# Attention on one core: the mask of the exponentials divided between VectorE and GpSimd

### What is the reference?

```python
scores = scale * np.matmul(q, k.transpose(0, 1, 3, 2))        # q, k, v: (4, 8, 576, 64), f32
kth = np.partition(scores, -top_k, axis=-1)[..., -top_k:-top_k + 1]   # top_k = 32
scores = np.where(scores >= kth, scores, -1000000000.0)
scores = scores - np.max(scores, axis=-1, keepdims=True)
attn = np.exp(scores)
attn = attn / (np.sum(attn, axis=-1, keepdims=True) + 1e-09)
return np.matmul(attn, v).astype(np.float32)
```

### What was edited?

In 64 tiles GpSimd masks the last 144 columns, in 32 tiles the last 72, in 48 none. It does so in two instructions, a comparison into the score tile and a product into the exponentials; VectorE masks the columns before them. The 32 tiles are those in which GpSimd also copies a piece of weights; in the 48 it scales or subtracts one. GpSimd issues `rest` of tile t + 1 ahead of the mask of tile t, and each piece of weights waits for tile t's threshold. Who waited for `kept` now waits for VectorE's and GpSimd's part.

```diff
+POOL_COLUMNS, FEW_COLUMNS = 144, 72
+        def pool_columns(t):
+            n = piece_at(t)
+            if n is None:
+                return POOL_COLUMNS
+            return FEW_COLUMNS if piece_part(n)[1] == (0 if n < 2 * PIECES else 1) else 0
+        def wait_kept(eng, t):
+            eng.wait_ge(kept, t + 1)
+            at_least(eng, pool_kept, shared_to[t + 1])
...
+            def mask_last(t, s):
+                cols = slice(S - pool_columns(t), S)
+                wait_all(pool, (picked, t + 1), (exped, t + 1))
+                pool.tensor_scalar(score[:, s % SB, cols], score[:, s % SB, cols], g["thr"][:, t:t + 1], None,
+                                   ALU.is_ge).then_inc(marked, 1)
+                pool.wait_ge(marked, shared_to[t] + 1)
+                pool.tensor_tensor(prob[:, s % PB, cols], prob[:, s % PB, cols], score[:, s % SB, cols],
+                                   ALU.mult).then_inc(pool_kept, 1)
+            rest(0, 0)
             for t in range(TILES):
-                rest(t, t % WRAP)
-                for first, at, count in ((0, WIN_AT, 2 * PIECES), (2 * PIECES, WOUT_AT, 3 * PIECES)):
-                    if at <= t < at + count:
-                        pool.wait_ge(picked, t)
-                        prepare(first + t - at)
+                if t + 1 < TILES:
+                    rest(t + 1, (t + 1) % WRAP)
+                if shares[t]:
+                    mask_last(t, t % WRAP)
+                if piece_at(t) is not None:
+                    pool.wait_ge(picked, t + 1)
+                    prepare(piece_at(t))
...
             def save_scores(t, s):
-                at_least(act, kept, t - SB + 1)
+                if t >= SB:
+                    wait_kept(act, t - SB)
...
+                    cols = slice(0, S - pool_columns(t))
                     wait_all(dve, (picked, t + 1), (exped, t + 1))
-                    dve.scalar_tensor_tensor(out=prob[:, s % PB, 0:S], in0=score[:, s % SB, :], scalar=g["thr"][:, t:t + 1],
-                                             in1=prob[:, s % PB, 0:S], op0=ALU.is_ge, op1=ALU.mult).then_inc(kept, 1)
+                    dve.scalar_tensor_tensor(out=prob[:, s % PB, cols], in0=score[:, s % SB, cols], scalar=g["thr"][:, t:t + 1],
+                                             in1=prob[:, s % PB, cols], op0=ALU.is_ge, op1=ALU.mult).then_inc(kept, 1)
...
             def turn(t, s):
-                pe.wait_ge(kept, t + 1)
+                wait_kept(pe, t)
```

More of the change, by code:

```diff
@@ L228, in attend_quick @@
         picked = sem("picked")
-        kept = sem("kept")
+        kept, marked, pool_kept = sem("kept"), sem("marked"), sem("pool_kept")
         exped = sem("exped")
@@ L234, in attend_quick, with piece_at, piece_part @@
         out_saved = sem("out_saved")
+        def piece_at(t):
+            if WIN_AT <= t < WIN_AT + 2 * PIECES:
+                return t - WIN_AT
+            if WOUT_AT <= t < WOUT_AT + 3 * PIECES:
+                return 2 * PIECES + t - WOUT_AT
+            return None
+        def piece_part(n):
+            return divmod(n, 2) if n < 2 * PIECES else divmod(n - 2 * PIECES, 3)
+        def pool_columns(t):
[3 more added lines that the diff above has]
+            return FEW_COLUMNS if piece_part(n)[1] == (0 if n < 2 * PIECES else 1) else 0
+        shares = [pool_columns(t) > 0 for t in range(TILES)]
+        shared_to = [sum(shares[:t]) for t in range(TILES + 1)]
+        def wait_kept(eng, t):
+            eng.wait_ge(kept, t + 1)
+            at_least(eng, pool_kept, shared_to[t + 1])
         block = ctx.enter_context(nc.Block())
@@ L312, in prepare @@
             def prepare(n):
-                k, part = divmod(n, 2) if n < 2 * PIECES else divmod(n - 2 * PIECES, 3)
+                k, part = piece_part(n)
                 at = slice(k * PIECE, (k + 1) * PIECE)
```

### What does the profiler show before the change?

One profiled execution on the slowest core, in us unless ns is written; L12 is line 12 of the kernel. 1 busy time (PEld: TensorE's weight loads), 2 busy tenths in 40 slices (PEclk: granted clock), 3 DMA queues, 4 the chain that ended last, 5 costly groups with the idle time before them and its releaser, 6 DMA issues. The chain is left out here.

```text
span 1073.1 us, 20908 instructions
## 1 busy us (share of the span) xinstructions
PE 920.9 (86%) x6119; PEld 789.7 (74%) x6119; DVE 743.0 (69%) x3272; ACT 560.1 (52%) x1305; POOL 349.6 (33%) x381
## 2 busy tenths in 40 slices
PE   5888888888888888886239999999999999999985
PEld 3767667767676667665138898989898888889874
DVE  5999999999999999996833625353443535253533
ACT  5899899998989899995121212221221214221211
POOL 4444455554446666652110011111111111441101
PEclk9999999999999999999569999999999999999997
DMA  3024222111422222100230010101000002200000
GB/s 108 24 61 139 61 61 61 49 45 39 129 61 61 62 60 61 26 14 4 103 112 9 15 43 11 32 10 32 20 22 20 22 27 93 98 32 24 10 10 9
DMA packets 45963, 50.38 MB, mean 47 GB/s; under 512 B 24369, under 2 KB 32561, under 8 KB 45874
## 3 DMA queue, kind: packets, MB, share of 16 engines
q1 hardware_dynamic: 42514, 38.06, 12.0%
q0 software_dynamic: 3360, 11.30, 3.2%
HBM read 76.99 MB, written 10.63 MB: 82 GB/s over the span
## 5 line engine op out<-in xcount | busy, mean ns | idle before, releaser
L294 POOL TENSOR_TENSOR rests<-score,side 128x576 f32<-128x576 f32 x144 | 203.2, 1412 | 217.3 <-ACT side L354 217.3
L554 PE MATMUL bank<-v_sb,prob_t 128*128 128x146 f32 (+1 forms) x1440 | 231.2, 297 | 0.0
L431 DVE MAX8 cand<-score 128x8 f32<-128x82 f32 (+1 forms) x1008 | 218.9, 234 | 0.0
L554 PEld LDWEIGHTS bank<-v_sb,prob_t 128*128 128x128 f32 (+1 forms) x1440 | 194.4, 190 | 21.3
L537 PE MATMUL bank<-ident,prob 128*128 128x128 f32 x720 | 114.3, 286 | 73.4 <-DVE prob L475 72.1
L537 PEld LDWEIGHTS bank<-ident,prob 128*128 128x128 f32 x720 | 78.4, 143 | 123.5 <-DVE prob L475 123.3
L354 ACT ACTIVATE side<-score,bounds 128x576 f32<-128x576 f32 x144 | 111.8, 776 | 30.2 <-DVE bounds L470 30.2
L475 DVE SCALAR_TENSOR_TENSOR prob<-score,bounds,prob 128x576 f32<-128x576 f32 x144 | 115.3, 801 | 0.2
L525 PE MATMUL bank<-k_sb,q_sb 64*128 64x288 f32 (+1 forms) x576 | 112.5, 434 | 3.0 <-ACT score L346 3.0
L365 ACT ACTIVATE prob<-score,neg_max 128x576 f32<-128x576 f32 x144 | 109.5, 760 | 0.3 <-ACT neg_max L360 0.2
L447 DVE MAX8 top<-rests 128x8 f32<-128x576 f32 x144 | 107.0, 743 | 0.9 <-POOL rests L294 0.9
(11 more groups left out here) (186 smaller groups left out, 1824.6 us busy)
## 6 DMA issues: line engine op xcount, KB each, us to landing
raw<-w SPq DMA_DIRECT2D x22, 2048.0 KB
vg_sb<-v_g SPq DMA_DIRECT2D x16, 328.0 KB, 3.7
q_sb<-q_t SPq DMA_DIRECT2D x16, 320.0 KB, 3.0
x_rows<-x_all SPq DMA_DIRECT2D x16, 292.0 KB
k_sb<-k_t SPq DMA_DIRECT2D x16, 288.0 KB, 3.4
v_sb<-v SPq DMA_DIRECT2D x32, 128.0 KB, 2.3
raw<-w_in SPq DMA_DIRECT2D x1, 2048.0 KB, 9.0
raw<-w_out SPq DMA_DIRECT2D x1, 2048.0 KB, 9.8
```

The lines of the kernel that those rows point to most:

```text
L294: pool.tensor_tensor(rests[:, s % 2, :], score[:, s % SB, :], side[:, s % 2, :], ALU.mult).then_inc(rested, 1)
L431: ins = dve.max(cand[:, sa % 2, 8 * n:8 * n + 8], score[:, sa % SB, CUTS[n]:CUTS[n + 1]])
L554: ins = pe.matmul(out_ps[s % 2], prob_t[0:k, s % 2, c, :], v_sb[s // NT][0:k, c, :], start=(c == 0), stop=(c == KC - 1))
```

### How fast was the old version?

| | |
|---|---|
| time, median of 3 runs | 1074.66 us (1074.33 to 1075.66) |
| profiled execution's own time | 1074.85 us |
| its span | 1073.1 us |
| 250 to 350 us: VectorE busy | 100.00 us, 567 instructions |
| the same stretch: ScalarE busy | 89.96 us |
| the same stretch: TensorE busy | 86.74 us |
| the same stretch: GpSimd busy | 49.22 us |
| granted TensorE clock there | 1.00 |

### What did the forecast say?

The prediction took VectorE to bound the attention. From 1074.66 us it subtracted 11.5 for the shorter masks and added 3.8 for hindrance and 0.5 for the last tile, giving 1067.5 us, with 1062 to 1083 in 8 cases of 10.

### What happened to the run time?

Change in run time: +0.49%.

The changed kernel takes 1080.53 us (1079.88 to 1081.13, 6 runs) against 1075.32 us (1074.33 to 1075.81, 6 runs) for the kernel before: 5.2 us longer, a ratio of 1.0049 with a 95% interval of 1.0036 to 1.0062.

A forecast was written before the change was run, and what follows sets the result against it.

The forecast's parts named there:

- VectorE bounds the attention: In the attention, VectorE's rows show no idle time while ScalarE and GpSimd wait, so what leaves VectorE should leave the span.
- 144 columns save some 143 ns in 64 tiles, 72 save 72 ns in 32, 11.5 us in all: VectorE's mask, at about 1.0 ns a column, was to shorten in these tiles: 9.2 + 2.3 = 11.5 us.
- GpSimd's comparison about 0.60 and product about 0.49 us, so it has the time: GpSimd's mask instructions at 144 columns; with `rest` 2.5 us of a 3.36 us step.
- Two engines reading SBUF seem to hinder each other, 0.06 us in 64 tiles, 3.8 us: The small VectorE instruction comes earlier beside `rest` after a shorter mask; 0.06 us in 64 tiles adds 3.8 us.
- a meeting that was nearly over: `rest` ran until 288.37 us; the small VectorE instruction begun at 288.10 took 0.29 us against a mean of 0.235.
- its rival: GpSimd's product holds VectorE's mask until it ends, 0.39 us in 64 tiles or 25 us: 1088 us; chance of slower 0.3.
- The last tile's mask ends some 0.5 us later: At the end of the attention, the last tile's mask ends later on GpSimd, adding 0.5 us.

### Why was the prediction right about the work and wrong about the outcome?

The change made the kernel 5.2 us slower because GpSimd's product, which reads SBUF, starts 0.05 us ahead of VectorE's mask (the instruction that sets exponentials below the threshold to zero) in 61 of the 64 tiles with 144 columns on GpSimd and holds it up for 0.255 us (900 against 645 ns with GpSimd's mask left out), while 144 fewer columns save only 0.155 us (800 to 645). With GpSimd's comparison and product alone beside the old full-width mask the kernel took 1091.34 against 1074.66 us; with VectorE's narrowing alone, GpSimd's columns left unmasked, 1064.96; with a fill that only writes in place of the product, the same columns left unmasked, 1067.76.

Point by point:

- "VectorE bounds the attention": right. It has no idle time before or after, and the narrowing alone brought 9.7 us.
- "144 columns save some 143 ns in 64 tiles, 72 save 72 ns in 32, 11.5 us in all": right; measured 155 and 74 ns, 9.9 + 2.4 = 12.3 us.
- "GpSimd's comparison about 0.60 and product about 0.49 us, so it has the time": right, 0.642 and 0.489. That GpSimd had time to spare said nothing about when it would read.
- "Two engines reading SBUF seem to hinder each other, 0.06 us in 64 tiles, 3.8 us": this is the step that failed. The forecast took the price from a meeting that was nearly over, where `rest` (GpSimd's 1.41 us product of scores and signs) had 0.27 us to run when `pick` (VectorE's 0.23 us instruction that gives the threshold) started. It charged this to `pick` and `rest` alone and put the mask's wait for GpSimd's product at nothing. `pick` paid nothing in the mean (0.225 us behind a tile with 144 columns, against 0.237 before). The meeting that counts is the mask and the product, at 0.255 us each, 61 x 0.255 = 15.6 us. The forecast had it as its rival, a mask held until the product's end, 0.39 us in 64 tiles or 25 us, and gave a slower kernel a chance of 0.3. The rival's mechanism was the right one; its size was too large because the mask isn't held until the product's recorded end. (The figures written beside it, 1.0 + 0.49 - 1.18, give 0.31 us and not 0.39.) In the trace the mask starts at 102.83 and is 0.255 us longer than alone, so it gets going at about 103.085, an estimate, while the product is recorded until 103.27: about 0.185 us earlier.
- "The last tile's mask ends some 0.5 us later": too small. The last `pick` is 3.55 us later than before, the flag that VectorE writes at the end of the attention 4.64 us (502.61 to 507.25), so some 1.1 us come after the last tile's threshold, where nothing hides GpSimd's two instructions. About 0.4 us of it lie in two VectorE instructions with one input that run beside them, a cast (0.54 us, before 0.23) and an integer step (0.32 us, before 0.22), and about 0.7 us in VectorE's wait for TensorE (2.02 us, before 1.35). The other 0.5 us of the span's 5.1 weren't traced to a cause.

The sum with the measured terms is -12.3 + 15.6 + 1.1 = +4.4 us of the 5.2 measured. Of the 0.8 us that it leaves open, about 0.2 lie ahead of the last `pick` (3.3 by the sum, 3.55 measured) and most of the rest behind the flag.

The price could be read before the change, in another place of the same trace. At the end of the attention of the kernel before, where VectorE has no chunks left to rank, `pick` comes early beside `rest`; the timeline there:

```profile
495.19 1.41 POOL L294 TENSOR_TENSOR rests<-score,side 128x576 f32<-128x576 f32 x1 [1.65 <-ACT side L354]
...
495.66 0.96 DVE L453 SCALAR_TENSOR_TENSOR pick<-counts,balance,top 128x9 f32<-128x9 f32 x1
```

An instruction of 0.23 us takes 0.96: it ends at 496.62, as `rest` does at 496.60. That isn't a hindrance but a hold, and it speaks for the rival: the trace before the change bore the rival out by 0.73 us in this place, not only by the 0.06 us that the forecast found. The meeting that the forecast read fits it too: if `rest` lets go about 0.185 us before its recorded end, as the product does, `pick` waits 0.085 us and takes 0.32 us by this estimate, against 0.29 recorded. The small price was the end of a hold.

### What carries over to other kernels?

Work moved from VectorE to GpSimd has a place in time as well as a length. Before moving it, look where GpSimd's reading instructions will stand against VectorE's instructions with two inputs in SBUF, and make GpSimd's part end by the time they start, or start after them: at 96 columns, where the product ran 0.21 us into the mask, the same division gained 0.43%, at 144, where it ran 0.44 us into it, it lost 0.49%. When two engines are suspected of hindering each other, look in the trace for the longest record of the short instruction, not for its mean or for a meeting that is nearly over.

### What did the runs show of the hardware?

- A VectorE instruction with two inputs in SBUF and a GpSimd instruction that reads SBUF exclude each other, and whichever started first goes on unhindered. With the product 0.05 us ahead, VectorE's mask goes from 645 to 900 ns; with the mask 0.05 us ahead, GpSimd's copy goes from 398 to 928 ns and the mask stays at 726. A GpSimd fill that only writes leaves the mask at 645 ns. The Trainium skill, "SBUF — State Buffer", section "Who interferes with whom", states this rule, fills excepted and the order of starting included, and the runs agree in these parts.
- The Trainium skill, "SBUF — State Buffer", section "SBUF: two separate sides", has the pair taken "for the whole instruction". By the records the hold ends earlier, by estimates from two runs: about 0.185 us before the product's recorded end with 144 columns, and with 96 columns a product that runs 0.21 us into the mask costs it only about 0.03 us, so about 0.18. Whether the last part of GpSimd's record is writing or recording was not tried.
- With one input it depends on the instruction. VectorE's ranking of 82 columns took 230 ns in the mean beside the changed kernel's GpSimd work and 232 before. A cast of 128x144, which comes once in a run, took 0.54 us beside GpSimd's product and 0.51 beside a fill, against 0.23 with GpSimd idle; so for the cast a fill is not free.
- In these kernels GpSimd's comparison with one input costs more than its product with two: 642 against 489 ns at 144 columns, 521 against 386 at 96, 469 against 339 at 72.
